# Residual of the first layer's weight tiles and clearing of the inverse array: moved to GpSimd's queue

## The diff under test

GpSimd runs the subtraction that makes the low half of all 72 weight tiles, in their order, each when ScalarE's high half is there; VectorE's queue no longer holds it. The clears of `Wsys` lie in the same queue: the one for the inverse of round 1 ahead of the first tile, the one for inverse r (2 to 5) behind tile `SOLVE[r] + 1`, that is behind tiles 9, 19, 29 and 40. Semaphores, buffers, loads and all matmuls are as they were.

```diff
@@ GpSimd
-            for r in range(1, NR):
-                pool.wait_ge(zeros, 3)
+            def clear(r):
                 pool.wait_ge(turned, 2 * r)
                 ops.memset(Wsys, 0.0).then_inc(cleared, 1)
+
+            pool.wait_ge(zeros, 3)
+            clear(1)
+            for t in range(NR * FG):
+                pool.wait_ge(g_whi, t + 1)
+                ops.tensor_tensor(w_lo[:, t % DEEP], w_raw[:, t % DEEP], w_hi[:, t % DEEP].bitcast(F32), ALU.subtract).then_inc(g_wlo, 1)
+                for r in SOLVE:
+                    if t == SOLVE[r] + 1:
+                        clear(r)
@@ VectorE
-            def split_w(t):
-                if t < NR * FG:
-                    dve.wait_ge(g_whi, t + 1)
-                    ops.tensor_tensor(w_lo[:, t % DEEP], w_raw[:, t % DEEP], w_hi[:, t % DEEP].bitcast(F32),
-                                      ALU.subtract).then_inc(g_wlo, 1)
-
@@ VectorE, before the loop over tiles
             mask_cross(1, 1)
-            split_w(0)
             mask_cross(1, 2)
             mask_cross(1, 3)
-            split_w(1)
@@ VectorE, in the loop, between gated(t) and split_gated(t)
                     if t == BUILD[w] + 1:
                         add_state(2 * w)
-                split_w(t + 2)
                 split_gated(t)
```

## The program it belongs to

```python
def _attn_ref(q, k, v, beta):
    B, H, S, D = q.shape                      # 4, 8, 768, 48
    k_n = k / (np.linalg.norm(k, axis=-1, keepdims=True) + 1e-06)
    state = np.zeros((B, H, D, D), dtype=np.float32)
    y = np.zeros_like(q)
    for t in range(S):
        kt, vt, bt = (k_n[:, :, t], v[:, :, t], beta[:, :, t, None])
        y[:, :, t] = np.einsum('bhd,bhde->bhe', q[:, :, t], state)
        v_old = np.einsum('bhde,bhd->bhe', state, kt)
        state = state + bt[:, :, :, None] * np.einsum('bhd,bhe->bhde', kt, vt - v_old)
    return y.astype(np.float32)

x = attention output as [3072, 384]
g = x @ w_gate                                # first layer, d_ff 1536
x = (g * (1.0 / (1.0 + np.exp(-g))) * (x @ w_val)) @ w_out
h = x @ w_in                                  # second layer, d_ff 2048
y = np.where(h > 0.0, h, np.exp(np.minimum(h, 0.0)) - 1.0) @ w_out
```

## Where the time went without the edit

| | |
|---|---|
| time, median of 3 runs | 1031.29 us (1028.97 to 1034.23) |
| time of the profiled execution | 1030.16 us |
| its span | 1028.4 us |
| TensorE busy | 994.3 us (97%) |
| TensorE weight loads | 823.2 us (80%) |
| VectorE busy | 654.0 us (64%), 1079 instructions |
| ScalarE busy | 425.4 us (41%) |
| GpSimd busy | 12.8 us (1%), 17 instructions |
| mean granted TensorE clock | 0.983 |

### Profiler output for the unedited kernel

How to read it: one execution, slowest core, us unless ns; L and a number is a source line. 1 busy time by engine, 2 the same in 40 slices (tenths; PEclk the granted TensorE clock), 3 DMA queues, 4 the chain that set the end, 5 groups by cost and what they waited for, 6 DMA issues and landing times.

```text
span 1028.4 us, 22079 instructions
## 1 busy us (share of the span) xinstructions
PE 994.3 (97%) x9734; PEld 823.2 (80%) x9734; DVE 654.0 (64%) x1079; ACT 425.4 (41%) x663; POOL 12.8 (1%) x17
## 2 busy tenths in 40 slices
PE   7888989999999999999999999999999999999998
PEld 7787878777787787777888888888888888888887
DVE  6857966996798697777345565554554545445444
ACT  4354354444453445434445555333333333333322
POOL 3000000000000000000000000000000000000000
PEclk9779999999999999999999999999999999999999
DMA  7754864751683286245235651101001010010000
GB/s 174 192 145 142 225 150 137 197 144 49 184 215 103 73 213 172 60 125 172 70 101 172 229 172 54 42 1 62 1 1 62 1 62 1 0 62 1 32 1 31
DMA packets 76575, 103.50 MB, mean 101 GB/s; under 512 B 49680, under 2 KB 49808, under 8 KB 76272
## 3 DMA queue, kind: packets, MB, share of 16 engines
q1 hardware_dynamic: 74448, 99.07, 34.4%
q10 hardware_dynamic: 2032, 3.02, 1.0%
HBM read 81.10 MB, written 13.11 MB: 92 GB/s over the span
## 4 chain that ended last, share of the span: by engine, by line
PE 62%; DVE 4%; SPq 1%; issue 1%; DMA 1%; ACT 0%
PE pU L978 28%; PE pD L978 17%; PE pC L978 10%; PE pF L978 8%; DVE w_lo L612 1%; DVE area L528 1%; DVE area L556 1%; DVE area L560 1%; DMA w_raw<-w 1%; DVE h_raw L631 0%; SPq L277 0%; DVE h_lo L635 0%; SPq L272 0%; DVE area L605 0%; ACT area L753 0%
## 5 line engine op out<-in xcount | busy, mean ns | idle before, releaser
L641 DVE TENSOR_SCALAR eh_raw<-pU 128x512 f32<-128x512 f32 x96 | 66.4, 691 | 174.6 <-PE pU L978 174.5
L853 ACT ACTIVATE eh_raw<-eh_raw 128x512 f32<-128x512 f32 x96 | 60.7, 632 | 188.4 <-DVE eh_raw L641 188.4
L978 PEld LDWEIGHTS pC<-area 32*32 32x32 f32 (+5 forms) x4992 | 98.7, 128 | 35.0 <-issue 29.2
L978 PE MATMUL pC<-area 32*32 32x32 f32 (+6 forms) x4992 | 107.1, 214 | 13.1 <-issue 3.4
L978 PE MATMUL pU<-x_hi,w_hi 128*128 128x512 f32 x288 | 115.5, 401 | 0.3 <-issue 0.3
L753 ACT ACTIVATE w_hi<-w_raw 128x1152 fp32r<-128x1152 f32 x72 | 83.9, 1165 | 71.9 <-DMA w_raw<-w 71.9
L978 PE MATMUL pU<-x_hi,w_lo 128*128 128x512 f32 x288 | 112.6, 391 | 0.0
L978 PE MATMUL pU<-x_hi,e_hi 128*128 128x512 f32 x288 | 112.0, 389 | 0.0
L978 PE MATMUL pU<-x_lo,e_hi 128*128 128x512 f32 x288 | 112.0, 389 | 0.0
L978 PE MATMUL pU<-x_hi,e_lo 128*128 128x512 f32 x288 | 112.0, 389 | 0.0
L978 PE MATMUL pU<-x_lo,w_hi 128*128 128x512 f32 x288 | 112.0, 390 | 0.0
(11 more groups left out here) (123 smaller groups left out, 1725.6 us busy)
## 6 DMA issues: line engine op xcount, KB each, us to landing
w_raw<-w SPq DMA_DIRECT2D x72, 576.0 KB, 4.0
area<-kv SPq DMA_DIRECT2D x12, 768.0 KB, 5.5
e_raw<-w SPq DMA_DIRECT2D x16, 384.0 KB, 4.6
area<-kq SPq DMA_DIRECT2D x9, 512.0 KB, 6.9
x<-y SPq DMA_DIRECT2D x6, 768.0 KB, 5.9
x_raw<-x SPq DMA_DIRECT2D x6, 768.0 KB, 5.8
area<-kq SPq DMA_DIRECT2D x11, 384.0 KB, 8.2
area<-area SPq DMA_DIRECT2D x24, 128.0 KB, 3.3
```

The source lines that it names most:

```text
L641: ops.tensor_scalar_min(eh_raw[:, t % 3], pU[:, t % 2], 0.0).then_inc(low_done, 1)
L853: nc.scalar.activation(h, h, ACT.Exp).then_inc(exp_done, 1)
L978: return nc.tensor.matmul(out, lhsT, rhs, start=start, stop=stop)
```

## Timing with the edit

The kernel now needs 5.4% more time.

The kernel with the change took 1089.95 us (1084.21 to 1093.17) beside 1031.82 us for the one before: a ratio of 1.0544, 95% interval 1.0503 to 1.0585. It is 5.4% slower.

What follows compares the result with a forecast made beforehand. The prediction took TensorE to bound the changed stage. It summed -4 us given back and +7 us of hindrance between VectorE and GpSimd to +3 us, giving 1034 us, range 1023 to 1048.

Steps and rivals of the forecast that it cites:

- a fifth of the delay would reach the end: Of at most 37 us of VectorE delay from GpSimd's subtraction, a fifth, 7 us, was to reach TensorE.
- The number of tiles and the price of one: Some 4 tiles of each of 5 inverses, where VectorE is full: 20 x 1.9 = 37 us of delay at worst.
- The time that it gave for half of them: Strongest way to clearly slower: half of the 37 us arrive at TensorE, which gives about 1047 us.
- VectorE was nearly full only in a few stretches: VectorE nearly full only in stretches such as 440 to 470 us, with 26.87 of 30 us busy.
- taking the subtraction from VectorE gives back little: Of 97.6 us taken from VectorE, at most TensorE's 8.9 us of waits come back; half counted, -4 us.
- GpSimd keeps up and the clears are in time: GpSimd needs 1.1 to 3.2 us per tile, one coming about every 7.6 us; clears stay ahead of their inverse.

## Looking back

### Why the prediction was wrong

**The main cause.** While GpSimd runs its subtraction, a VectorE instruction that begins with two inputs in SBUF, the on-chip memory, finishes only when GpSimd is done. VectorE's instructions stood still for 117.6 us in the whole kernel, and 72.1 us of that lay in 28 weight tiles in which VectorE, busy with the elimination steps of an inverse, had almost no idle time. These 28 tiles took 205.0 us before and 262.6 us after: 57.6 us of the 61 between the two profiled executions (58 between the medians). With the same queue, order and length on GpSimd, but plain writes in place of the subtraction, the kernel took 1024.9 us in place of 1089.95, and VectorE was busy for 568.6 us in place of 686.2.

The Trainium skill's SBUF — State Buffer (Who interferes with whom) says that a VectorE instruction with two SBUF inputs contends with a GpSimd instruction that reads SBUF and not with one that only writes it. The runs agree with both halves: the instruction that makes the low half of a tile's result began beside GpSimd's subtraction in 35 tiles and took 1.0 to 3.0 us in 32 of them, and at most 0.70 us in all 72 tiles when GpSimd only wrote, 48 of them begun beside a write. That the reading is what matters in the subtraction, no run here shows, as none has GpSimd read without subtracting.

**That a fifth of the delay would reach the end: the step that failed most.** The prediction feared just this stall. It priced it as up to 3.2 us for each tile in place of 1.355, in some 20 tiles where VectorE is full, 37 us at worst, and let a fifth, 7 us, reach TensorE. The fifth had no row behind it. In the 28 full tiles the changed kernel took 66.4 us more than the kernel in which GpSimd only writes, with 72.1 us of stall in them: nine tenths arrived, and not a fifth. The other 45 us of stall lay elsewhere, 32 of them in the last 17 tiles, where VectorE has time to spare. When GpSimd subtracted only the last 15 tiles, 30 us of stall cost nothing (1033.49 us beside 1032.43).

**The number of tiles and the price of one.** VectorE was full in 28 tiles, not 20. Each took 57.6 / 28 = 2.06 us longer, beside 1.9 foreseen, but that the price came out is luck, as both of its parts were off. The stall was 72.1 / 28 = 2.6 us and not 3.2, and the moved subtraction gave back 0.48 us in such a tile and not 1.355. Even with the whole of its 37 us the prediction would have said 1031 - 4 + 37 = 1064 us, 26 us short. The time that it gave for half of them, 1047 us, is by its own terms 1046.

**That VectorE was nearly full only in a few stretches: wrong, and the root of both.** It was read from busy shares, 82.01 of 100 us from 200 to 300. That average mixes tiles with attention, in which VectorE waits for TensorE, with tiles that hold eliminations and no attention, in which it doesn't. In the kernel before, the tile from 281.97 to 287.63 us, inside that very stretch, has no gap of 0.1 us on VectorE: its 5.66 us are the length of VectorE's queue. With the stall and without the subtraction such a tile took 7.53 us. TensorE, busy throughout the 5.66 us as well, could not hide it: it stood idle for 47.7 us of the first layer in place of 14.9.

**That taking the subtraction from VectorE gives back little: right in kind.** The prediction counted 4 us. Without stalls it is 7.5 us (1032.43 to 1024.9, ratio 0.9913). It is so much less than the 97.6 us of the subtraction for two reasons. The full tile above gains only 0.48 us (5.66 to 5.18), because the subtraction had filled the 0.70 us in which VectorE waits for ScalarE's high half of the result, and that wait is now bare. And with only writes on GpSimd, TensorE was busy for 542.68 of the 550 us from 80 to 630, so at most 7 us more were to be had there.

**That GpSimd keeps up and the clears are in time: right.** The subtraction took 2.73 us on it, within the estimate of 1.1 to 3.2, GpSimd waited 429.5 us for ScalarE's high halves, and no engine waited for a low half or a clear of its. When it wrote once and not three times, 1.5 us less for each tile, the kernel took 1022.85 us beside 1024.9, a difference within the noise.

The Trainium skill's GPSIMD Engine Reference (Elementwise — side-by-side cycle accounting) gives about 2.6 cycles for each element of a two-input operation at 1.2 GHz, by which 1152 columns would be an estimated 2.5 us; most of them took 2.62 to 2.69 here.

**What the prediction had not thought of: the clock.** With the stalls TensorE was granted less of its clock, a mean of 0.95 over the first layer in place of 1.00, in short stretches at 1.2 GHz between those at 2.4 GHz. It was busy 27 us longer there and idle 33 us longer, and with only writes on GpSimd it was back at 1.00, so the low clock follows from the stalls. It explains little of the loss. In the 28 full tiles of the changed kernel VectorE never waited for TensorE, only 0.70 us a tile for ScalarE, so there the slower matmuls filled time in which TensorE would have waited. What is left for the clock are the few us that the other tiles lost, 6 us together; how much of that is the clock's, no run here separates.

### What to carry to other kernels

Before work is moved to GpSimd, look at what VectorE does meanwhile: if those are instructions with two SBUF inputs and GpSimd's operation reads SBUF as this subtraction does, the two run one after the other, as if the work had stayed on VectorE at GpSimd's slower pace (2.73 us in place of 1.355). Move what only writes, or move it to where VectorE's timeline shows waits. Read how full an engine is from its timeline over one period of the loop, not from its share over a hundred microseconds.

### What the runs showed of the hardware

The stall is not seen as a wait: it is inside the duration of VectorE's instruction, and what gives it away is the mean of a group: VectorE's h_lo, the low half of a tile's result, went from 686 to 1506 ns. Instructions that take one input from PSUM, TensorE's output memory, were not held up: 39 began beside GpSimd's subtraction, and none took over 0.70 us.

It works in the other direction too. VectorE and then GpSimd in the kernel after, where VectorE came first (x_lo is the low half of the tokens, area holds the inverse, w_lo is the moved subtraction):

```profile
296.75 1.76 DVE L627 TENSOR_TENSOR x_lo<-x_raw,x_hi 128x1536 fp32r<-128x1536 f32 x1
298.43 2.89 DVE L564 TENSOR_TENSOR area<-area 128x252 f32<-128x252 f32 x1
```

```profile
296.88 4.16 POOL L512 TENSOR_TENSOR w_lo<-w_raw,w_hi 128x1152 fp32r<-128x1152 f32 x1 [2.88 <-ACT w_hi L752]
```

GpSimd starts 0.13 us behind x_lo and takes 4.16 us in place of 2.68: it waits for x_lo, which keeps its 1.76 us. Then VectorE's next elimination instruction, 0.41 us long in the kernel before, waits for GpSimd and takes 2.89. GpSimd lost little by this, as 68 of its 72 subtractions took 2.62 to 2.88 us; VectorE lost 117.6 us.
